# The turning of the first q and k, and the work between the last attention tile and the first expert window, in another order

**Trace summary.** The page is one execution under the profiler, slowest core; times in us unless marked ns, Lnnn a source line. Parts: engine busy times, 40 slices in busy tenths (PEclk is TensorE's granted clock), DMA queues, the critical chain, the costliest instruction groups (busy, mean ns, idle before and its releaser), DMA issues.

```text
span 797.0 us, 14742 instructions
## 1 busy us (share of the span) xinstructions
PE 781.1 (98%) x5344; PEld 728.2 (91%) x5346; DVE 480.0 (60%) x898; ACT 287.3 (36%) x517; POOL 79.8 (10%) x113
## 2 busy tenths in 40 slices
PE   8999989999999999999999999999999999999996
PEld 6888877999999999999999999999999999999994
DVE  5568776657657548566665787654654655444371
ACT  4565652544535536534212333222131222210121
POOL 2000023012012012010001000021001011110002
PEclk9999988999999999999999999999999999999998
DMA  8889725395875965947963359776455456544502
GB/s 200 216 219 236 212 88 186 127 325 179 295 280 181 335 226 198 363 138 296 340 259 110 109 212 391 257 286 232 149 199 211 185 203 231 187 178 157 206 1 79
DMA packets 115953, 169.07 MB, mean 212 GB/s; under 512 B 63325, under 2 KB 82815, under 8 KB 115903
## 3 DMA queue, kind: packets, MB, share of 16 engines
q1 hardware_dynamic: 111583, 157.45, 58.2%
q0 software_dynamic: 4176, 10.92, 4.2%
q10 hardware_dynamic: 144, 0.04, 0.0%
HBM read 131.34 MB, written 37.06 MB: 211 GB/s over the span
## 4 chain that ended last, share of the span: by engine, by line
PE 95%; DVE 2%; POOL 1%; issue 1%; ACT 0%; POOLq 0%; DVEq 0%
PE pz L1883 33%; PE po L1908 18%; PE py L1828 15%; PE pu L1817 9%; PE pu L1799 4%; PE pscore L1598 2%; PE pout L1647 2%; PE pu L1807 2%; PE pout L1622 2%; PE pq L1586 1%; PE px_tok L1609 1%; PE pstate L1634 1%; PE px L1776 1%; PE pk L1586 1%; PE pscore L1677 1%; PE plog L1696 1%
## 5 line engine op out<-in xcount | busy, mean ns | idle before, releaser
L1883 PE MATMUL pz<-x_hi,w_hi 128*128 128x384 f32 x504 | 170.1, 338 | 0.3 <-DVE u L1461 0.3
L1883 PE MATMUL pz<-x_hi,w_lo 128*128 128x384 f32 x504 | 169.7, 337 | 0.0
L1883 PE MATMUL pz<-x_lo,w_hi 128*128 128x384 f32 x504 | 169.2, 336 | 0.0
L1461 DVE TENSOR_TENSOR u<-pz,p 128x384 f32<-128x384 f32 x72 | 40.2, 558 | 116.6 <-PE pz L1883 116.6
L1883 PEld LDWEIGHTS pz<-x_hi,w_hi 128*128 128x128 f32 x504 | 94.5, 187 | 3.8 <-DVE u L1461 0.9
L1883 PEld LDWEIGHTS pz<-x_lo,w_hi 128*128 128x128 f32 x504 | 94.7, 188 | 0.6
L1883 PEld LDWEIGHTS pz<-x_hi,w_lo 128*128 128x128 f32 x504 | 94.6, 188 | 0.0
L991 ACT COPY p<-pz 128x384 f32<-128x384 f32 x36 | 17.3, 481 | 212.6 <-PE pz L1883 212.6
L1364 DVE TENSOR_TENSOR w_lo<-land,w_hi 128x1024 fp32r<-128x1024 f32 x56 | 68.2, 1218 | 30.7 <-ACT w_hi L915 30.7
L1908 PE MATMUL po<-wo_hi,g_hi 128*128 128x512 f32 x216 | 84.2, 390 | 0.0
L1908 PE MATMUL po<-wo_hi,g_lo 128*128 128x512 f32 x216 | 84.2, 390 | 0.0
(11 more groups left out here) (241 smaller groups left out, 1361.7 us busy)
## 6 DMA issues: line engine op xcount, KB each, us to landing
land<-in_moe_w_dram SPq DMA_DIRECT2D x64, 512.0 KB, 7.7
w_hi<-bilinear_weights SPq DMA_DIRECT2D x31, 896.0 KB, 4.6
w_lo<-bilinear_weights SPq DMA_DIRECT2D x31, 896.0 KB, 6.9
bilinear_weights<-w_hi SPq DMA_DIRECT2D x12, 896.0 KB, 6.0
bilinear_weights<-w_lo SPq DMA_DIRECT2D x12, 896.0 KB, 7.9
wo_land<-in_moe_w_out_dram SPq DMA_DIRECT2D x18, 512.0 KB, 3.6
y_columns<-y_out SPq DMA_DIRECT2D x8, 672.0 KB, 5.3
q_in<-in_q_dram SPq DMA_DIRECT2D x16, 256.0 KB, 3.6
```

Source lines behind the costliest of these rows:

```text
L1461: nc.vector.tensor_tensor(dst, pz[n % 2][:, 0:T], more, ALU.add).then_inc(z_kept_dve, 1)
L1883: ins = nc.tensor.matmul(pz[n % 2][:, 0:T], w, m, start=(k in FRESH and j == 0 and i == 0), stop=(j == DH2 - 1 and i == 2), skip_group_che ...
```

**Timings so far.**

| | before |
|---|---|
| median of three runs | 799.07 us |
| profiled execution, own time | 798.78 us |
| its span | 797.0 us |
| TensorE busy | 781.1 us (98%) |
| VectorE busy | 480.0 us (60%) |
| ScalarE busy | 287.3 us (36%) |
| GpSimd busy | 79.8 us (10%) |
| DMA, mean over the span | 212 GB/s |
| chain that ended last | TensorE 95%, VectorE 2%, GpSimd 1%, issue 1% |
| first q transposes | at 6.15 us |
| first matmul of the first window | at 128.64 us |

**Computes.**

```python
scores = (1 / sqrt(64)) * q @ k.T          # q, k, v: (4, 8, 576, 64)
x = (scores * Dmat) @ v                     # Dmat: gamma[h] ** (i - j), lower triangle
x = x.transpose(0, 2, 1, 3).reshape(2304, 512)

logits = x @ w_gate                         # 8 experts, one chosen per token
e = argmax(logits)
x = softmax(logits)[e] * sigmoid(x @ w_output_gate)[e] * (relu(x @ w1[e]) @ w2[e])   # F = 1024

out = ((x @ w_a) * (x @ w_b)) @ w_out       # 2304 x 512 -> 1536 -> 512
```

**Patch.** At the start, q and k of a tile each have a semaphore of their own, both for "scaled" and for "turned"; the first tile's are turned once the identity is there, with no wait for the other constants, and behind 8 matmuls of zeros, not 13. The loads of q and k of the next tile are issued ahead of v of this one. Four VectorE operations on tokens and rows move from ahead of the first tile to the second tile.

Between attention and the first window, the last x is turned and tiles 0 to 3 are placed ahead of the first rank; tiles 4 to 13 stand ahead of the second rank and 14 to 18 behind it (before: 0 to 5 and 6 to 18). One matmul of zeros ahead of the last place is gone, and 7 stand ahead of the window, not 9. `place_and_choose` interleaves the ranks of three tiles with the choice of the next one, the choice first, and releases GpSimd's rows as its last operation.

```diff
         @block.sync
         def _(sp):
-            def load_tile(b, c):
+            from_q_k_v = ((q, q_in, q_in_done), (k, k_in, k_in_done), (v, v_in, v_in_done))
+
+            def load_tile(b, c, which=from_q_k_v):
                 r = ROWS[c]
-                for src, dst, done in ((q, q_in, q_in_done), (k, k_in, k_in_done), (v, v_in, v_in_done)):
+                for src, dst, done in which:
                     rows = src.rearrange("b h s d -> s b h d")[c * P:c * P + r, bass.ds(b, 1)]
                     sp.dma_start(dst[0:r, c, :].rearrange("s (b h d) -> s b h d", b=1, h=H), rows).then_inc(done[c], 16)
 
                     dst = land[0][:, bass.ds(i + DC, 1), :].rearrange("p u (g n) -> p u g n", g=2)
                 sp.dma_start(dst, src).then_inc(first_in[kind], 16)
 
-            load_tile(0, 0)
-            load_tile(0, 1)
-            load_tile(0, 2)
+
+            load_tile(0, 0, from_q_k_v[0:2])
+            for c in range(2):
+                load_tile(0, c + 1, from_q_k_v[0:2])
+                load_tile(0, c, from_q_k_v[2:])
             sp.wait_ge(zeroed, 2)
             for n, w in enumerate((w_gate, w_output_gate)):
                 sp.dma_start(w_route[:, :, n * E:(n + 1) * E],
                              w.rearrange("(d p) e -> p d e", p=P)).then_inc(const_in, 16)
-            for c in range(3, C):
-                load_tile(0, c)
+            for c in range(2, C):
+                if c + 1 < C:
+                    load_tile(0, c + 1, from_q_k_v[0:2])
+                load_tile(0, c, from_q_k_v[2:])
             with sp.Fori(0, B - 1) as b:
                 for c in range(C):
...
             pool.wait_ge(consts, steps[0])
 
-            generated(nc.gpsimd.affine_select(out=ident[:], in_=ident[:], compare_op=ALU.not_equal, fill=1.0, base=0,
-                                              pattern=[[1, P]], channel_multiplier=-1))
+            nc.gpsimd.affine_select(out=ident[:], in_=ident[:], compare_op=ALU.not_equal, fill=1.0, base=0,
+                                    pattern=[[1, P]], channel_multiplier=-1).then_inc(ident_ready, 1)
             generated(nc.gpsimd.affine_select(out=causal[:], in_=causal[:], compare_op=ALU.is_ge, fill=0.0, base=0,
...
         def _(act):
             def turn_qk(b, c):
                 r = ROWS[c]
-                act.wait_ge(qk_turned, b * C + (c + 1))
+                act.wait_ge(q_turned, b * C + (c + 1))
                 nc.scalar.copy(qT[:, c, :, 0:r], pq[:, :, 0:r]).then_inc(qT_ready, 1)
+                act.wait_ge(k_turned, b * C + (c + 1))
                 nc.scalar.copy(kT[:, c, :, 0:r], pk[:, :, 0:r]).then_inc(kT_ready, 1)
...
                 step(nc.vector.tensor_scalar(blks[:, 0:n], blks[:, 0:n], SHIFT, None, ALU.subtract))
                 nc.vector.scalar_tensor_tensor(out=slots_of[:, 0:n], in0=picks[:, 0:n], scalar=-float(NB), in1=blks[:, 0:n],
                                                op0=ALU.mult, op1=ALU.add)
-                ins = nc.vector.scalar_tensor_tensor(out=rows[:, 0:n], in0=blks[:, 0:n], scalar=-float(R), in1=ranks[:, 0:n],
-                                                     op0=ALU.mult, op1=ALU.add)
-                if n == C:
-                    step(ins)
-                else:
-                    ins.then_inc(rows_ready, 1)
+                step(nc.vector.scalar_tensor_tensor(out=rows[:, 0:n], in0=blks[:, 0:n], scalar=-float(R), in1=ranks[:, 0:n],
+                                                    op0=ALU.mult, op1=ALU.add))
+
+
+            def place_and_choose(b, n, t):
+
+                base = b * STEPS_B
+
+                def steps_done(count):
+                    last_steps[0] += count
+                    dve.wait_ge(tile_step, base + last_steps[0])
+
+                dve.wait_ge(logged, t + 1)
+                nc.vector.scalar_tensor_tensor(out=ranks_x[:, 0:n, :], in0=plog[:, 2 * E:(2 + n) * E].rearrange("p (c e) -> p c e", e=E),
+                                               scalar=-HALF, in1=hots[:, 0:n, :], op0=ALU.add, op1=ALU.mult).then_inc(tile_step, 1)
+                nc.vector.tensor_reduce(top1[:], plog[:, 0:E], X, ALU.max).then_inc(tile_step, 1)
+                nc.vector.tensor_reduce(hots_sum[:], hots[:, 0:n, :].rearrange("p c e -> p e c"), X, ALU.add).then_inc(tile_step, 1)
+                steps_done(3)
+                nc.vector.scalar_tensor_tensor(out=cand[:], in0=plog[:, 0:E], scalar=top1[:], in1=rev[:],
+                                               op0=ALU.is_ge, op1=ALU.mult).then_inc(tile_step, 1)
+                nc.vector.tensor_reduce(ranks[:, 0:n], ranks_x[:, 0:n, :], X, ALU.add).then_inc(tile_step, 1)
+                nc.vector.tensor_tensor(hot_sum[:], hot_sum[:], hots_sum[:], ALU.add).then_inc(tile_step, 1)
+                steps_done(3)
+                nc.vector.tensor_reduce(pick1[:], cand[:], X, ALU.max).then_inc(tile_step, 1)
+                nc.vector.tensor_scalar(blks[:, 0:n], ranks[:, 0:n], 1.0 / R, SHIFT, ALU.mult, ALU.add).then_inc(tile_step, 1)
+                nc.vector.tensor_copy(logits[:, t, :], plog[:, 0:2 * E])
+                steps_done(2)
+                nc.vector.tensor_scalar(hot_now[:], cand[:], pick1[:], None, ALU.is_equal).then_inc(hot_ready, 1)
+                nc.vector.tensor_scalar(blks[:, 0:n], blks[:, 0:n], SHIFT, None, ALU.subtract).then_inc(tile_step, 1)
+                keep_hot(t, P)
+                steps_done(1)
+                nc.vector.scalar_tensor_tensor(out=slots_of[:, 0:n], in0=picks[:, 0:n], scalar=-float(NB), in1=blks[:, 0:n],
+                                               op0=ALU.mult, op1=ALU.add)
+                nc.vector.scalar_tensor_tensor(out=rows[:, 0:n], in0=blks[:, 0:n], scalar=-float(R), in1=ranks[:, 0:n],
+                                               op0=ALU.mult, op1=ALU.add).then_inc(rows_ready, 1)
 
 
             def place_tile(b, c):
...
             scale_qk(0, 0)
             scale_qk(0, 1)
             dve.wait_ge(consts, CONSTS)
+
+            chain = [0]
+
+            def step(ins):
+
+                chain[0] += 1
+                ins.then_inc(dve_step, 1)
+                dve.wait_ge(dve_step, chain[0])
+
+            def prepare_tokens():
+
+                step(nc.vector.tensor_copy(token[:], token_i[:]))
+                step(nc.vector.tensor_scalar(token[:], token[:], float(MID), None, ALU.subtract))
+                nc.vector.memset(slots_f[:], 0.0)
+                step(nc.vector.tensor_scalar(row[:], row[:], HALF, None, ALU.subtract))
 
             def batch(b, first, last):
                 for c in range(C):
...
                                                 ALU.mult).then_inc(masked, 1)
                     if not (last and c >= C - 2):
                         scale_qk(*after(b, c, 2))
+                    if first and c == 1:
+                        prepare_tokens()
                     if c == 0 and not first:
...
                     if unit:
                         first_low(*unit)
                     if last and c == TOGETHER + 1:
-                        place_batch(b, TOGETHER, last_steps)
-                        choose(NT - 2, ROWS[-2], singles)
-                        keep_hot(NT - 2, ROWS[-2])
...
-            step(nc.vector.tensor_copy(token[:], token_i[:]))
-            step(nc.vector.tensor_scalar(token[:], token[:], float(MID), None, ALU.subtract))
-            nc.vector.memset(slots_f[:], 0.0)
-            step(nc.vector.tensor_scalar(row[:], row[:], HALF, None, ALU.subtract))
+                        place_and_choose(b, TOGETHER, NT - 2)
...
         def _(pe):
             def turn_qk(b, c):
                 r = ROWS[c]
-                pe.wait_ge(scaled, b * (2 * C) + (2 * c + 2))
-                if r < P:
-                    pe.sem_inc(alone_pe, 1)
-                for m, dst in ((q_in, pq), (k_in, pk)):
+                for n, (m, dst, turned) in enumerate(((q_in, pq, q_turned), (k_in, pk, k_turned))):
+                    pe.wait_ge(scaled, b * (2 * C) + (2 * c + n + 1))
+                    if r < P:
+                        pe.sem_inc(alone_pe, 1)
                     for j in range(HP):
                         last = nc.tensor.transpose(dst[:, j, 0:r], m[0:r, c, j * P:(j + 1) * P], ident[0:r, 0:r])
-                last.then_inc(qk_turned, 1)
+                    last.then_inc(turned, 1)
...
             pe.wait_ge(idle_ready, 1)
-            keep_busy(13, plog[:])
+            keep_busy(8, plog[:])
+            pe.wait_ge(ident_ready, 1)
+            turn_qk(0, 0)
             pe.wait_ge(consts, CONSTS)
-            turn_qk(0, 0)
...
             batches(pe, batch)
 
             log_parts(B - 1, C - 1, NT - 1)
+            turn_x(B - 1, C - 1)
+            for t in range(4):
+                place(t)
             pe.wait_ge(hot_ready, B + 1)
             rank().then_inc(last_ranked, 1)
             pe.wait_ge(rank_read, 1)
             pe.wait_ge(log_part_kept, NT)
             pe.sem_inc(alone_pe, 1)
```

(36 more changed lines are left out.)

**Estimate beforehand.** The chain from the two changed stretches on was taken as almost wholly TensorE's, so savings shift all behind: 1.5 us at the start plus 1.15 between attention and the first window, 2.65 off 799.07, gives 796.4 us (795.0 to 798.0).

**Effect.** The edit hardly moved the run time (-0.36%).

The changed kernel takes 796.52 us, the median of ten runs (794.67 to 797.37), against 799.05 us before (ten runs, 798.03 to 800.5): ratio of the changed kernel to the one before 0.9964, 95% interval 0.9953 to 0.9975, or 2.5 us less. Run once more beside a later experiment it took 795.35 us, ratio 0.9959 (0.9946 to 0.9973). The profiled execution took 797.05 us.

A forecast was written before the change was run, and what follows sets the result against it.

The forecast's parts named there:

- The start: Before the first scores: q turned and copied while k is scaled, scores near 7.0 us instead of 8.49, 1.5 us saved.
- The work behind k's arrival: At the start, from 5.6 us: k's transposes (about 0.6), its 0.59 copy and some latency, scores near 7.0.
- The load order: At the start: asking for the second tile's q and k ahead of v keeps that tile from eating the 1.5 us.
- TensorE was taken to be the path through all of attention: Behind the two changed stretches: the chain is almost wholly TensorE's, so what either saves shifts all behind it.
- Between attention and the window: Last attention tile to first window: sooner choice, fewer places behind the second rank; last place 119.78 to about 118.6, about 1.15 us.
- The part up to the last place: Chain of choice, rank, choice, rank with TensorE's placing between: last place moves from 119.78 to about 118.6 us at the earliest.
- GpSimd's rows would then set the end: Ahead of the last places: GpSimd needs until 117.76 us as before, so tile 17 is placed at about 118.15 at the earliest.
- the gather, and the window with it, follows the last place unchanged: Behind the last place: the gather follows it, so the saving of about 1.15 us carries on to all behind.
- The danger that was named: First window: clock rising only within its matmuls, half speed losing some 5 us, ending about 801; slower by over 0.3%: 0.06.

**Why the prediction was right, and where its steps were not.**

The forecast was 796.4 us (795.0 to 798.0); it came out at 796.52. The total was right, two of its terms were too large, and a term it did not have filled the hole. That the total came out within 0.2 us was luck.

**The main cause.** The gain is made in the attention stage, by turning the first q and k without waiting for the other constants and by letting ScalarE copy q as soon as q is turned. With the changes to the start and to attention alone, and all the work behind the last tile as before, the kernel took 796.72 us (ratio to the kernel before 0.9966, against 0.9964 with everything). About half of it is the semaphore of q's own: with ScalarE waiting for both q and k again and everything else changed, the kernel took 797.8 us (ratio 0.9983), so this alone is worth 1.5 of the 2.5 us by the ratios, whose intervals just touch, and 1.2 by the traces (0.5 at the start and 0.7 in the later batches).

**The start: 1.5 us predicted, 1.0 measured.** The mechanism was right: the first scores waited for GpSimd's last constant, and moved from 8.49 to 7.49 us. The work behind k's arrival was sized right: 2.1 us from the start of k's scaling to the scores in the prediction, 2.17 to 2.18 in the four profiles where the clock was up by then and ScalarE copied q alone. The term was too large because the sum took the arrival of k from the one profile before (scaled from 4.88 us); in the changed kernel's first profile it was scaled from 5.31. In seven profiles with the new start that time lay between 4.72 and 5.35. Whether loading the next tile's q and k ahead of v makes the first k later is not shown: it was scaled from 4.88 and 4.78 in two profiles with the old load order, and from 4.72 to 5.35, 5.12 in the mean, in six with the new. In the profile where q, k and v were loaded in the old order it was 4.78, and the scores still began at 7.51, as the transposes came while the clock was at half and took 1.06 us for four and not 0.66. In the five profiles with the whole new start the scores began at 6.89 to 7.49, a lead of 1.0 to 1.6 us. The four VectorE operations moved out of the first tile had no part in it that shows: the masking of the first scores began 1.24 us after them before (9.73) and 1.23 now (8.72).

**The load order: said to be needed, and it was not.** The prediction held that asking for the second tile's q and k ahead of the first v keeps that tile from eating the gain. With the old order the second tile's scores started at 11.12 us, with the new one at 11.09, and the time was 796.62 us (ratio 0.9966). The k of the second tile came 0.7 us later and had that much room.

**Missing: the first tile of each later batch, 0.7 us.** The prediction spoke of the separate semaphores for the first tile only. TensorE was taken to be the path through all of attention, and nearly was; but in the first tile of a batch the previous batch's last tile has the parts of its logits copied by ScalarE behind the q and k copies, and TensorE waited for that. Releasing the q copy by q's transposes moves the whole row of copies up, and the lead grows by 0.26, 0.23 and 0.21 us in the three batches (1.01 to 1.72 us). With the common release back, all three steps are gone: the lead was the same at the second tile and at the last, within 0.02 us.

**Between attention and the window: 1.15 us predicted, 0.2 to 0.6 measured, not told from zero.** The part up to the last place (the last matmul that adds a tile's tokens to the table of slots) was about right: it began 11.47 us after the last tile's scores before, 10.54 after, 0.93 less; in a second profile of the changed kernel, with the clock up for longer, it had ended 1.4 us sooner than before (10.38 us after those scores and not 11.79). That GpSimd's rows would then set the end was true where the clock stayed high: in that second profile TensorE waited 1.26 us for them ahead of the last three places. In the first profile the places ran at the lower clock, the second rank came later, and the very last place waited for VectorE instead. What failed is the step that the gather, and the window with it, follows the last place unchanged. In the first profile the gather was issued 2.67 us sooner, but of 2.65 us of lead at the last place 2.17 were left at the window's first matmul and 1.26 at its second layer, 0.91 of it lost to matmuls at 1.2 GHz. In the second profile of the same kernel the clock was back ahead of the window, and the stretch from the last tile to the second layer took 34.11 us, not 35.85; before it took 35.39. So in these profiles the new work gave 1.3 us or cost 0.5, with the time at which the clock rose. With the clock at half for 13.7 us in each, the new work (with 9 zeros ahead of the window) took 34.50 us and the old 35.39 and 35.34, so that its own worth at like clock is some 0.9 us; over all executions it was 0.2 to 0.6 (ratios 0.9964 and 0.9959 against 0.9966).

**The danger that was named.** The prediction named a late clock as the strongest way to lose, with 5 us. It happened in two of the four profiles that have the new work and its 7 zeros unaltered, at 0.9 us and not 5. The 5 us had no working; 2.1 us of the window at half clock cost 0.9. In the first profile the zeros ahead of the window ran from 119.98 us and the clock was up at about 128.6; in the second they ran from 119.41 and it was up at about 124.1, ahead of the window.

**What stays open.** Whether the two zeros taken away, or the gap of 0.8 us while TensorE waits for the second part of the rows, make the late rise likelier. With 9 zeros and no gap the kernel took 795.89 us (ratio 0.9960), the same as the changed kernel run beside it (795.35, 0.9959). With two zeros in the gap it took 795.16 (0.9948), and the intervals overlap. Of four profiles with the 7 zeros two had the late rise; of four with 9 in all, there or as 7 and 2, none had: too few to tell.

**What to carry to other kernels.**

A semaphore that stands for two results is a wait for the later one: split it where the consumer takes them in order, and look for what is queued behind that consumer, since here 0.7 of the 1.2 us that the traces show for the split came from there. When a gain is made just ahead of a stretch in which the matmul engine has little to do, read the granted clock behind it in more than one profile before counting it. A data arrival read from one profile is worth no more than its spread, here 0.6 us in a term of 1.5.

**What the runs showed of the hardware.**

The granted clock changed at other places in each execution of nearly the same instructions. Behind the last attention tile it fell to half at about 111.5 us in one profile of the changed kernel and at about 117.3 in the other, and was back at about 128.6 and 124.1. TensorE was busy for 1.53 of the 2 us from 110 to 112 in the first, and for 2.64 of the 4 us from 112 to 116 in the second; ahead of either rise it had run zeros from 120.0 and 119.4 us on, and then the first transposes of gathered rows, with waits between them. In the profile of the kernel that copied q and k together the clock was also at 0.50 from 7.6 to 11.0 us, behind a stretch with waits of 0.63 and 1.25 us between the first transposes and the first scores. The Trainium skill (TensorE: Matmul & The Clock Gate, "Part 1: The HAM clock gate") says that the gate's timing does not start anew with a kernel and so varies from run to run; the two profiles of one kernel agree, with the clock up at 128.6 and at 124.1 and 35.85 and 34.11 us for the same stretch. A difference of this size can make most of the spread of the ten times (2.7 us), as the long stages behind took 652.9 to 653.5 us in every profile; of those ten only one was profiled, so this is argued and not shown.
